# Attention and two feed-forward blocks on one core: half of the block moves and the stores of y from ScalarE's queue, SyncE's half in two groups

## The diff under test

```diff
+LAG_MOVE = LEAD + TILES - 1 + LAG_T + 1

+        def move(n, a, c):
+            return (zbuf[c * SQ:(c + 1) * SQ, a, 0:FIRST[c + 1] - FIRST[c], :],
+                    ybuf[a * SQ:(a + 1) * SQ, n % 2, FIRST[c]:FIRST[c + 1], :])

 # SyncE
-            def move_blocks(n):
+            def move_blocks(n, y):
                 sp.wait_ge(s_t, TILES * (n + 1))
-                for y in range(2):
-                    if n >= 1:
-                        sp.wait_ge(s_pv[y], n)
-                    for c in range(QD):
-                        for a in (2 * y, 2 * y + 1):
-                            sp.dma_start(zbuf[...], ybuf[...]).then_inc(s_z[y], 16)
+                if n >= 1:
+                    sp.wait_ge(s_pv[y], n)
+                for c in range(QD):
+                    dst, src = move(n, 2 * y, c)
+                    sp.dma_start(dst, src).then_inc(s_z[y], 16)

-            def store_y(ck, m):
-                sp.wait_ge(s_ye, KD * ck + (m + 1))
-                sp.dma_start(yp[ck, :, m, :], g_raw[:, raw_y(m), :]).then_inc(s_ya_out[raw_y(m)], 16)

-                if pair_at(s, LEAD + TILES - 1 + LAG_T) is not None:
-                    move_blocks(pair_at(s, LEAD + TILES - 1 + LAG_T))
+                for y in range(2):
+                    if pair_at(s, LAG_MOVE + y) is not None:
+                        move_blocks(pair_at(s, LAG_MOVE + y), y)
...
-                for ck, m in y_done(s - 2):
-                    store_y(ck, m)

 # ScalarE
+            def store_y(ck, m):
+                act.wait_ge(s_ye, KD * ck + (m + 1))
+                act.dma_start(yp[ck, :, m, :], g_raw[:, raw_y(m), :]).then_inc(s_ya_out[raw_y(m)], 16)
+
+            def move_blocks(n, y, half):
+                act.wait_ge(s_t, TILES * (n + 1))
+                if n >= 1:
+                    act.wait_ge(s_pv[y], n)
+                for c in (2 * half, 2 * half + 1):
+                    dst, src = move(n, 2 * y + 1, c)
+                    act.dma_start(dst, src).then_inc(s_z[y], 16)

             for s in range(STEPS):
+                for ck, m in y_done(s - 2):
+                    store_y(ck, m)
                 for part in range(X_PARTS):
...
                     exp_of(tile_at(s))
                 for ck, f in hidden_done(s - 1):
                     activation_hi(ck, f)
+                for y in range(2):
+                    for half in range(2):
+                        if pair_at(s, LAG_MOVE + 2 * y + half) is not None:
+                            move_blocks(pair_at(s, LAG_MOVE + 2 * y + half), y, half)
                 for n, part in kq_parts_at(s):
                     split_kq_hi(n, part)
```

More of the change, by code:

```diff
@@ L375, in load_values @@
                 sp.dma_start(vs_rest[0:DH, par, :, :], v_rest[n]).then_inc(s_v_in[par], 16)
-            def move_blocks(n):
+            def move_blocks(n, y):
                 sp.wait_ge(s_t, TILES * (n + 1))
-                for y in range(2):
-                    if n >= 1:
-                        sp.wait_ge(s_pv[y], n)
-                    for c in range(QD):
-                        for a in (2 * y, 2 * y + 1):
-                            sp.dma_start(zbuf[c * SQ:(c + 1) * SQ, a, 0:FIRST[c + 1] - FIRST[c], :],
-                                         ybuf[a * SQ:(a + 1) * SQ, n % 2, FIRST[c]:FIRST[c + 1], :])\
-                                .then_inc(s_z[y], 16)
+                if n >= 1:
[3 more added lines that the diff above has]
+                    sp.dma_start(dst, src).then_inc(s_z[y], 16)
             def load_early(j):
```

## The computation

```python
# q, k, v: 4 batches x 8 heads x 576 x 64, f32
scores = scale * q @ k^T
thresh = max(scores) - tau
scores = where(scores >= thresh, scores, -1e9)
attn = exp(scores - max) ; attn = attn / (sum(attn) + 1e-9)
x = (attn @ v)  as 2304 x 512
h = x @ w_in            # 512 x 2048
g = max(h, 0) + alpha * min(h, 0)
x2 = g @ w_out          # 2048 x 512
out = (((x2 @ w1) * (x2 @ w2)) @ w3) @ w_out2   # 512 -> 1024 -> 1024 -> 512
```

## Where the time went without the edit

| | |
|---|---|
| three runs | 1154.72, 1155.2, 1159.88 us; median 1155.2 |
| the profiled execution | 1154.45 us, of which the span of instructions is 1152.7 us |
| mean granted clock of TensorE | 0.959 of full speed |
| busy over the span | PE 87%, DVE 45%, POOL 42%, ACT 36% |
| DMA | 155.86 MB, mean 135 GB/s |

### Profiler output for the unedited kernel

How to read it: one execution, slowest core, us unless ns; L and a number is a source line. 1 busy time by engine, 2 the same in 40 slices (tenths; PEclk the granted TensorE clock), 3 DMA queues, 4 the chain that set the end, 5 groups by cost and what they waited for, 6 DMA issues and landing times.

```text
span 1152.7 us, 18036 instructions
## 1 busy us (share of the span) xinstructions
PE 1004.4 (87%) x6848; PEld 915.6 (79%) x6848; DVE 513.5 (45%) x1243; ACT 411.9 (36%) x986; POOL 484.4 (42%) x647
## 2 busy tenths in 40 slices
PE   2689864597896969597999999999999999999998
PEld 2556633485675858486899999999999999999998
DVE  4878876586685858574123222232211111111111
ACT  5545554464454545342233333333311111111111
POOL 4756666575455656452133344444421121112111
PEclk9999986799798989989899999999999999999999
DMA  6589998659396766919344233433521110111000
GB/s 171 121 205 243 237 241 240 152 121 227 92 233 152 193 165 155 222 41 244 105 155 154 75 147 138 169 129 149 230 83 63 63 42 22 63 62 42 22 21 22
DMA packets 53415, 155.86 MB, mean 135 GB/s; under 512 B 8912, under 2 KB 21200, under 8 KB 49104
## 3 DMA queue, kind: packets, MB, share of 16 engines
q1 hardware_dynamic: 53328, 154.71, 47.4%
HBM read 79.70 MB, written 32.51 MB: 97 GB/s over the span
## 4 chain that ended last, share of the span: by engine, by line
PE 57%; SPq 16%; DMA 8%; DVE 7%; POOL 6%; issue 4%; ACT 3%; POOLq 0%; ACTq 0%
PE psum L650 18%; PE psum L618 18%; SPq L384 14%; PE psum L604 10%; PE psum L564 6%; DMA yp<-g_raw 4%; PE psum L529 2%; DVE nmx L811 2%; PE psum L512 2%; POOL g L926 2%; DMA raw_e<-weights 2%; DVE ybuf L837 1%; DVE e_ring L818 1%; PE psum L577 1%; DMA xs<-x_hl 1%
## 5 line engine op out<-in xcount | busy, mean ns | idle before, releaser
L926 POOL TENSOR_TENSOR g<-g_raw,g 128x288 fp32r<-128x288 f32 x192 | 158.2, 827 | 376.8 <-ACT g L795 235.0
L650 PE MATMUL psum<-xy,w_a 128*128 128x288 f32 x1536 | 206.1, 295 | 0.5 <-DVE y_buf L910 0.5
L650 PEld LDWEIGHTS psum<-xy,w_a 128*128 128x128 f32 x1536 | 205.2, 188 | 0.8 <-DVE y_buf L910 0.8
L512 PE MATMUL psum<-ks,qs 128*128 128x288 f32 x640 | 123.4, 324 | 62.3 <-DVE e_ring L818 48.1
L564 PE MATMUL psum<-xy,w_a 128*128 128x288 f32 x576 | 104.7, 330 | 70.5 <-DVE g_raw L850 63.4
L512 PEld LDWEIGHTS psum<-ks,qs 128*128 128x128 f32 x640 | 104.4, 210 | 77.2 <-DVE e_ring L818 56.1
L564 PEld LDWEIGHTS psum<-xy,w_a 128*128 128x128 f32 x576 | 90.1, 213 | 90.4 <-DVE g_raw L850 72.4
L818 DVE SCALAR_TENSOR_TENSOR e_ring<-psum,thr,e_ring 128x576 f32<-128x576 f32 x144 | 116.8, 811 | 52.6 <-ACT e_ring L706 52.2
L850 DVE SCALAR_TENSOR_TENSOR g_raw<-g_raw,beta_sb,psum 128x288 f32<-128x288 f32 x128 | 65.0, 512 | 163.1 <-ACT g_raw L729 163.1
L811 DVE TENSOR_REDUCE nmx<-psum 128x1 f32<-128x576 f32 x144 | 108.7, 755 | 35.3 <-PE psum L512 35.0
L958 POOL TENSOR_SCALAR e_ring<-e_ring,rden,uni 128x576 f32<-128x576 f32 x144 | 119.9, 832 | 5.8 <-DVE rden L829 5.7
(11 more groups left out here) (57 smaller groups left out, 1174.5 us busy)
## 6 DMA issues: line engine op xcount, KB each, us to landing
zbuf<-ybuf SPq DMA_DIRECT2D x128, 180.0 KB, 3.7
zbuf<-ybuf SPq DMA_DIRECT2D x128, 144.0 KB, 3.8
xy<-xs SPq DMA_DIRECT2D x16, 1152.0 KB, 5.6
raw_w<-weights SPq DMA_DIRECT2D x52, 256.0 KB, 3.4
k_raw<-k SPq DMA_DIRECT2D x32, 288.0 KB, 4.7
q_raw<-q SPq DMA_DIRECT2D x32, 288.0 KB, 6.0
xs<-x_hl SPq DMA_DIRECT2D x32, 288.0 KB, 3.5
ys<-xy SPq DMA_DIRECT2D x8, 1152.0 KB, 4.5
```

Of the source, the lines that this page charges most:

```text
L512: last = mm(dst, qs[:, par, at:at + P], ks[:, par, part, h, cols], start=(m == 0), stop=(m == 2 * len(terms) - 1))
L650: last = mm(psum[:, 2 * ab + f % 2, 0:CH], w_a[:, wp, slot, (f % 4) * P:(f % 4 + 1) * P], xy[c][:, xp, kt, :], start=(n == 0), stop=(n == ...
L926: sub = lambda out_, a, hi: nc.gpsimd.tensor_tensor(out_, a, hi.bitcast(F32), ALU.subtract)
```

## Measured

Run time went down by 3.9%.

The changed kernel takes 1111.94 us (median of 4 runs, 1105.63 to 1113.87) against 1155.32 us before in the same set: a ratio of 0.9607, 95% interval 0.9561 to 0.9653. Run again in the first group of experiments it took 1113.23 us (0.9628, 0.9602 to 0.9654). The forecast was 1114.

The account below looks back on a forecast made before the run. PE was taken to idle from 50 to 577 us behind transfers queued on SP. Waits removed, 75 us, less 34 us added gave 41 us off 1154.5, 1114 against the median; range 1086 to 1158.

Parts of the forecast that it names:

- one of its own signs: The forecast is wrong if PE waits for `zbuf`, or ACT's busy and issue time fills places 3 to 6.
- What bounds the kernel: All gain or loss lies from 50 to 577 us, where PE idles; after 577 us nothing the change touches.
- The waits for y, 55 us: ACT's waits for stores of y beside attention: five chunks at 12.1 us, less 6 us, removed.
- The waits for weights, 20 us: Loads behind eight moves, not 16: 28.9 us of weight waits less some 1 us for each of nine.
- about 16 us: Sign that would show the forecast: weight waits down from 45.6 us to about this.
- the nine waits: ACT's waits for weight pieces before the stretch with feed-forward work, 33.8 us in all.
- ScalarE's issues, 34 us: ACT's 128 moves at 0.65 us lengthen steps by 1.75 us per pair, 28 us; stores add 6.
- "What costs nothing": The last moves land before PE needs them: longest landing 4.8 us, cover 1 to 2 us thick.
- rival (c): Back-pressure reaches ACT: shared queues make its moves 1.56 us each, 100 us added in the sum, 1180 us; chance 0.14.
- (a): DMA transfers, not issues, hold the weights, so their 20 us of waits stay: 1134 us; chance 0.12.
- The 1188 us: Time if, by the skill's rule on issuing engines alone, the 75 us of waits would mostly stay.
- (b): SP's and ACT's issues wait for each other, 1.3 us at places 3 and 4: no change, 1154 us; chance 0.14.

Follow-up runs that it names:

- one later burst: Kernel before the change with one number changed: all 16 moves on SyncE one step later (place 3), nothing handed to ScalarE; 1093.84 us, ratio 0.9461.
- two groups of eight: Kernel with SyncE alone issuing: eight moves of y = 0 at place 3, eight of y = 1 at place 5, stores by SyncE; 1091.9 us, ratio 0.9445.
- small transfers: Kernel with all 16 moves on SyncE at place 3, plus two unread 8 KB transfers from ScalarE at each of places 3 to 6; 1100.83 us, ratio 0.9508.

## Afterwards

### Why the prediction was right or wrong

The time, 1114 for 1112, came out. Not all of its steps did, and by one of its own signs the forecast was wrong: PE does wait for `zbuf`. That the number fits is partly luck, since two errors of about the same size cancel (the two items on ScalarE's issues and on the landing).

*What bounds the kernel.* Right in the main. After the attention 3.7 us were lost rather than kept at zero: the last pair's product waits 5.15 us for its blocks inside that stretch, a case of the wait below.

*The waits for y, 55 us.* The size is right, and the cause is half of it. The prediction says "The stores leave SP's queue. That of y3 now goes out at place 2 from ACT". That does free the stores: with nothing else changed their waits fell from 58.2 to 1.3 us. But it is not needed: with the stores left on SyncE the waits vanish as well. `LAG_MOVE` puts the moves one step behind the store of y3, which ends the waits of h2 (38.9 us) even where SyncE keeps all 16 moves; those of y3 for the store of y0 (19.3 us) stay in that case, at 23.2. I read the diff as a change of issuer and overlooked its + 1. One look at the order of SP's loop, moves at step 9n + 20 ahead of a store in the same step, would have given it, and with it the cheaper change: the + 1 alone brought 62 us.

*The waits for weights, 20 us.* 26.0 us of waits went, where the working took 28.9 off before allowing for idle time. (Its sign "about 16 us" does not follow from it: 4.9 us of the nine waits and 5.9 of the one of 11.8 would be left, 10.8 in all; 19.6 are.) The stretch from tile 12 to chunk 0 shortened by 7.7 us, where 20 less five pairs of 1.75 would be some 11. The reason given was that eight moves stand ahead of a load instead of 16. But one later burst of 16 by SyncE alone has 26.1 us of these waits left over the span and two groups of eight 27.6, for 48.1 before and 22.0 in the changed kernel. So here too the later place alone gives most of the gain; eight moves at the old place were not run.

*ScalarE's issues, 34 us.* The price was near: the median of the 128 moves is 0.61 us and the mean 0.76, for the 0.65 taken. ACT in order of time in the changed kernel, the places of the earlier trace rows:

```profile
354.53 0.29 ACT L697 ACTIVATE thr<-nmx,tau_sb 128x1 f32<-128x1 f32 x1 [0.43 <-DVE nmx L827]
354.59 0.52 ACTq L731 DMA_DIRECT2D zbuf<-ybuf  x1
354.73 0.72 ACT L704 ACTIVATE e_ring<-psum,nmx 128x576 f32<-128x576 f32 x1
355.14 1.08 ACTq L731 DMA_DIRECT2D zbuf<-ybuf  x1
356.27 1.17 ACT L668 ACTIVATE q_raw<-q_raw 128x1152 f32<-128x1152 f32 x1 [0.82 <-issue]
...
358.29 0.30 ACT L697 ACTIVATE thr<-nmx,tau_sb 128x1 f32<-128x1 f32 x1
...
361.51 0.30 ACT L697 ACTIVATE thr<-nmx,tau_sb 128x1 f32<-128x1 f32 x1
...
367.42 0.29 ACT L697 ACTIVATE thr<-nmx,tau_sb 128x1 f32<-128x1 f32 x1 [1.56 <-DVE nmx L827]
```

The step behind place 4 is 3.76 us (354.53 to 358.29) for 2.82 before (384.74 to 387.56): longer by 0.94, where I had 1.3. Issuing begins before the exponential does, so of two moves only 0.82 us shows as idle time. Over chunks 1 to 4 the steps of places 3 to 7, from threshold to threshold, take 17.0 us in the mean; in the runs with the stores alone and with one later burst, where ScalarE issues no moves, they take 15.65. That is 1.3 us per pair, where the working had 1.75 for the moves and 0.65 for the stores. Were it so in all 16 pairs, the issues would cost some 21 us and not 34 (an estimate from these steps).

*"What costs nothing": the landing of the last moves.* Wrong. I put the longest landing at 4.8 us, that of a trace with one issuer, and called the cover 1 to 2 us thick. With x loaded beside them a move took 11.6 us, and PE waited 13.9 us in four places; holding x back took all but 1.3 us of these waits away. This term was missing from the sum, and the cheaper issues, some 13 us by the estimate above, made up for it.

*Sums.* Two of them do not follow from their own terms, without a bearing on the forecast: 0.68 us an issue gives 31 us, not 32, and rival (c) names 1.56 us at places 3 to 6 but its sum takes 0.78 at places 5 and 6.

*Rivals.* (a), that full DMA engines hold the weights, is out: their waits fell by more than half at the same DMA share (0.88 for 0.89). The section "Issuing engines are not separate DMA queues" of the Trainium skill's page "DMA: Bandwidth & Descriptors" says that a second issuer saves only the time on the sequencer that it takes to initiate a transfer, usually small beside the transfer itself. The 1188 us worked out by that rule did not come about: with the stores alone handed to ScalarE, 41 us went, because here the time saved was that of a whole burst of issues ahead of each store. For the moves themselves the runs agree with the rule, as a second issuer saved nothing there: the run with the moves alone, SyncE's half and ScalarE's, is 12 us slower than the run in which SyncE issues all of them at place 3. And the order within SyncE's queue was worth 62 us with one issuer.

(b) did not come about at the size given. Its sign was 1.3 us an issue by ScalarE at places 3 and 4 and 0.65 at 5 and 6; the means of the changed kernel are 0.73, 0.82, 0.68 and 0.81, and small transfers cost 0.41 us at the median in the middle of SyncE's burst. (c), back-pressure, may be there in part (SP's second group 1.07 us an issue, for 0.70 before) and remained below the price from which it decides. With all moves on ScalarE the kernel did end above the one before.

### What to carry to other kernels

When a transfer is late behind a burst in the same queue, first look at where in the loop the burst stands, and move it behind the transfer: here that cost 0.9 us of waits for moved blocks and won 62 us, where the second issuer for the stores won 41. An engine that computes pays for each issue wherever its own chain has no idle time, so doubling ScalarE's share turned a gain of 4% into a loss of 1%. A landing time read in a trace with one issuer need not hold once a large load from another queue runs beside the transfer: 4.8 us at most became 11.6. And a time that comes out does not prove the sum: run each half of a change by itself, as two halves can do the same work.

### What the runs showed of the hardware that was not expected

ScalarE begins to issue a transfer while its own earlier arithmetic still runs: the issue at 354.59 starts ahead of the exponential at 354.73. An issue of 8 KB took 0.33 us at best and 0.41 at the median beside a burst of the other queue, and the other queue's median stayed at 0.67 us (0.68 without). And a 144 KB move issued 1.2 us after a load of 1152 KB from the other queue landed after 11.6 us. With SyncE as the only issuer the longest landing of a move was 4.8 us in the kernel before and 6.6 with one later burst; with two queues and x held back it was 7.8, and with all moves on ScalarE and x from SyncE 10.5.
